# Attention, then a mixture of experts: other score banks and another order of the first six attention units

## What was changed

The two heads' scores get four possible bank pairs by name: units 0 and 1 keep theirs, unit 2 uses banks 6 and 7, and from unit 3 on odd units use banks 0-1 and even ones 2-3. Units 3 and 4 wait for the exponential of the unit whose bank they take over (units 0 and 1), units 0 to 2 for none. TensorE's program for units 0 to 5 is written out unit by unit. VectorE makes all four remainders of pair 0 ahead of the first merge; the roundings and remainders of pair 1 move one step later. The fills are products of 256 columns instead of 512: five at the start instead of three, two later instead of two and one, and they write bank 5. The memory cleared for them is half as large.

```diff
-    for name, cols in (("nb", 4), ("rs", 4 * QT), ("seg", E * QT), ("seg_e", E * QT), ("noise", E * NT), ("lgs", GL * NT),
+    for name, cols in (("nb", 8), ("rs", 4 * QT), ("seg", E * QT), ("seg_e", E * QT), ("noise", E * NT), ("lgs", GL * NT),
...
@@ -344,16 +344,23 @@
 
 
 
-        SC = [banks[:, 0:2, 0:2 * SEC], banks[:, 2:4, 0:2 * SEC]]
+        SC = [banks[:, 2 * i:2 * i + 2, 0:2 * SEC] for i in range(4)]
         flat = banks.rearrange("p b s -> p (b s)")
 
+        def score_banks(u):
+
+            return {0: 0, 1: 1, 2: 3}.get(u, (u + 1) % 2)
+
         def both(b, at):
 
             at += 2 * 512 * b
+            if b == 3:
+                lead = 512 + NS - P
+                return flat[:, at - lead:at - lead + 2 * (512 + NS)].rearrange("p (h s) -> p h s", h=2)[:, :, lead:lead + P]
             return flat[:, at:at + 2 * (512 + NS)].rearrange("p (h s) -> p h s", h=2)[:, :, 0:P]
 
-        OWN = [both(b, SEC) for b in range(2)]
-        PREV = [both(b, 0) for b in range(2)]
+        OWN = [both(b, SEC) for b in range(4)]
+        PREV = [both(b, 0) for b in range(4)]
         TP = [bank[4], bank[5]]
 
         def turned_out(u, count):
@@ -508,7 +515,7 @@
                 ins.then_inc(pool_step, 1)
                 pool.wait_ge(pool_step, done[0])
 
-            nc.gpsimd.memset(x_sb[:, 0, 0:4], 1.0).then_inc(spin_ready, 1)
+            nc.gpsimd.memset(x_sb[:, 0, 0:2], 1.0).then_inc(spin_ready, 1)
             for par in range(2):
                 nc.gpsimd.memset(v_sink[par][:], 0.0).then_inc(sinks_cleared, 1)
             nc.gpsimd.memset(ones1[:, 0:1], 1.0)
@@ -696,7 +703,7 @@
                                      scale=1.0 if piece % 2 else -SCALE).then_inc(qk_rounded, 1)
 
             def exp_step(u):
-                b, m = u % 2, u % 4
+                b, m = score_banks(u), u % 4
                 act.wait_ge(bias_ready, u + 1)
                 wait(act, probs_transposed, u - 3)
                 for hd in range(2):
@@ -739,10 +746,16 @@
                 exp_step(u + 1)
                 if u >= 4:
                     copy_xT(u - 4, 2)
-                if i + 1 < NP and t < 4:
+                if i == 0 and t > 0:
+                    for piece in (t - 2, t - 1):
+                        if piece == 0:
+                            act.wait_ge(q_loaded[1], 16)
+                            act.wait_ge(k_loaded[1], 16)
+                        round_qk(1, piece)
+                if 0 < i < NP - 1 and t < 4:
                     par1 = (i + 1) % 2
                     if t == 0:
-                        wait(act, scores_ready, QT * i)
+                        act.wait_ge(scores_ready, QT * i)
                         act.wait_ge(q_loaded[par1], 16 * ((i + 1) // 2 + par1))
                         act.wait_ge(k_loaded[par1], 16 * ((i + 1) // 2 + par1))
                     round_qk(par1, t)
@@ -874,7 +887,7 @@
 
             def merge(u):
 
-                b, t = u % 2, u % QT
+                b, t = score_banks(u), u % QT
                 dve.wait_ge(scores_ready, u + 1)
                 dve.sem_inc(units_begun, 1)
                 own, prev = OWN[b], PREV[b]
@@ -896,7 +909,7 @@
 
             def row_minima(u):
 
-                b = u % 2
+                b = score_banks(u)
                 dve.wait_ge(merged, merges[0])
                 V.tensor_reduce(rt["nb"][:, 2 * b:2 * b + 2], SC[b][:, :, SEC:2 * SEC], AX.X, ALU.min).then_inc(bias_ready, 1)
 
@@ -1044,8 +1057,8 @@
                 V.tensor_tensor(xT[:, 1], src, xT[:, 0].bitcast(fp32), ALU.subtract).then_inc(xT_ready, 1)
 
             V = nc.vector
-            qk_remainder(0, 0)
-            qk_remainder(0, 1)
+            for piece in range(4):
+                qk_remainder(0, piece)
             dve.wait_ge(masks_ready, 1)
             for u in range(0, PROBS, 2):
                 i, t = at_unit(u)
@@ -1053,12 +1066,15 @@
                 row_minima(u)
                 merge(u + 1)
                 row_minima(u + 1)
-                if u == 0:
-                    qk_remainder(0, 2)
-                    qk_remainder(0, 3)
+                if u == QT - 2:
+                    qk_remainder(1, 0)
+                    qk_remainder(1, 1)
+                if u == QT:
+                    qk_remainder(1, 2)
+                    qk_remainder(1, 3)
                 if u >= 4:
                     row_scales(u - 4)
-                if t > 0 and i + 1 < NP:
+                if t > 0 and 0 < i < NP - 1:
                     qk_remainder(i + 1, t - 2)
                     qk_remainder(i + 1, t - 1)
                 if u == PROBS - 3 * QT:
@@ -1278,22 +1294,22 @@
         def _(pe):
             T = nc.tensor
             pe.wait_ge(spin_ready, 1)
-            dense = x_sb[:, 0, 0:4].rearrange("p i h d -> p (i h d)")[:, 0:512]
+            dense = x_sb[:, 0, 0:2].rearrange("p i h d -> p (i h d)")[:, 0:2 * P]
 
             def fill(count):
 
                 for n in range(count):
-                    T.matmul(bank[7], dense[:, 0:P], dense, start=True, stop=True)
-
-            fill(3)
+                    T.matmul(TP[1][:, 0:2 * P], dense[:, 0:P], dense, start=True, stop=True)
+
+            fill(5)
             pe.wait_ge(consts_ready, 1)
 
             def scores(u):
                 i, t = at_unit(u)
-                b, par = u % 2, i % 2
+                b, par = score_banks(u), i % 2
                 if t % (QT // 2) == 0:
                     pe.wait_ge(qk_ready, 4 * i + (2 if t == 0 else 4))
-                wait(pe, probs_ready, u - 1)
+                wait(pe, probs_ready, u - 2 if u in (3, 4) else 0 if u < 3 else u - 1)
                 for hd in range(2):
                     for n, (a, b2) in enumerate(MM3):
                         d = slice(hd * D, (hd + 1) * D)
@@ -1348,24 +1364,29 @@
                 pe.wait_ge(counts_in, g + 1)
                 T.matmul(RANKS[g], ones[:], of_group("inc", g), start=False, stop=True).then_inc(ranks_ready, 1)
 
-            for u in range(0, PROBS, 2):
+            for u in range(3):
+                scores(u)
+            fill(2)
+            turn_probs(0)
+            scores(3)
+            turn_probs(1)
+            scores(4)
+            turn_probs(2)
+            values(0)
+            scores(5)
+            turn_probs(3)
+            values(1)
+            for u in range(QT, PROBS, 2):
                 scores(u)
                 scores(u + 1)
-                if u == 0:
-                    fill(2)
-                else:
-                    turn_probs(u - 2)
-                    turn_probs(u - 1)
-                if u == 2:
-                    fill(1)
-                if u >= 6:
-                    turn_x_back(u - 6)
-                    turn_x_back(u - 5)
+                turn_probs(u - 2)
+                turn_probs(u - 1)
+                turn_x_back(u - 6)
+                turn_x_back(u - 5)
                 if u == PROBS - 2:
                     rank_parts(0)
-                if u >= 4:
-                    values(u - 4)
-                    values(u - 3)
+                values(u - 4)
+                values(u - 3)
             turn_probs(PROBS - 2)
             turn_probs(PROBS - 1)
             values(PROBS - 4)
```

## The program it belongs to

```python
# q, k, v: (2, 8, 768, 64); n_sink 4; window 128
scores = scale * np.matmul(q, k.transpose(0, 1, 3, 2))
keep = is_sink | in_window            # 0 <= row - column < window
scores = np.where(keep, scores, -1000000000.0)
scores = scores - np.max(scores, axis=-1, keepdims=True)
a = np.exp(scores)
a = a / (np.sum(a, axis=-1, keepdims=True) + 1e-09)
attn_out = np.matmul(a, v)
# x: (1536, 512) <- attn_out; then
# noisy gates, best two of 8 experts: relu(x @ w1[e]) @ w2[e], weighted and summed
# then (h * tanh(softplus(h))) @ w_out with h = x @ w_in
```

## Where the time went without the edit

| what | value |
|---|---|
| time, median of 3 runs | 770.13 us (769.78 to 771.22) |
| profiled execution | 771.28 us, its span 769.5 us |
| TensorE (PE) busy over the span | 759.8 us, 99% |
| VectorE (DVE) / ScalarE (ACT) / GpSimd (POOL) busy | 508.8 / 284.6 / 312.8 us |
| PE busy, 0 to 5, 5 to 10, 10 to 15, 15 to 20 us | 3.47, 5.00, 4.16, 4.69 us |
| PE granted clock, every slice | 1.00 of full speed |

### Profiler output for the unedited kernel

The page is one execution under the profiler, slowest core; times in us unless marked ns, Lnnn a source line. Parts: engine busy times, 40 slices in busy tenths (PEclk is TensorE's granted clock), DMA queues, the critical chain, the costliest instruction groups (busy, mean ns, idle before and its releaser), DMA issues.

```text
span 769.5 us, 13278 instructions
## 1 busy us (share of the span) xinstructions
PE 759.8 (99%) x4238; PEld 626.1 (81%) x4239; DVE 508.8 (66%) x908; ACT 284.6 (37%) x595; POOL 312.8 (41%) x333
## 2 busy tenths in 40 slices
PE   8999999999999999999999999999999999999997
PEld 4888878888888888888888888877888888888886
DVE  5789975454545445454544445478999988888876
ACT  6988814121204003040040300355655555545443
POOL 5789839492915609247092918621110020000000
PEclk9999999999999999999999999999999999999999
DMA  5798436463622606326053624011110120010001
GB/s 187 237 300 269 146 84 190 151 204 99 223 92 98 202 31 209 114 72 228 27 189 112 213 89 124 28 55 29 29 55 1 55 56 1 0 55 1 1 1 55
DMA packets 49730, 82.93 MB, mean 108 GB/s; under 512 B 18320, under 2 KB 22480, under 8 KB 49680
## 3 DMA queue, kind: packets, MB, share of 16 engines
q1 hardware_dynamic: 31648, 33.90, 13.4%
q10 hardware_dynamic: 13600, 33.96, 13.3%
q0 software_dynamic: 4432, 14.43, 6.7%
HBM read 66.02 MB, written 16.26 MB: 107 GB/s over the span
## 4 chain that ended last, share of the span: by engine, by line
PE 90%; DVE 6%; ACT 2%; issue 1%; POOL 0%; DVEq 0%; ACTq 0%; POOLq 0%
PE bank L1459 22%; PE bank L1441 22%; PE bank L1515 14%; PE bank L1535 9%; PE bank L1540 4%; PE bank L1328 4%; PE bank L1425 4%; PE bank L1302 3%; PE bank L1311 2%; PE bank L1337 2%; PE bank L1418 2%; DVE recd L1220 1%; DVE nume L1222 1%; DVE nume L1254 1%; DVE recd L1218 1%
## 5 line engine op out<-in xcount | busy, mean ns | idle before, releaser
L601 POOL TENSOR_TENSOR wgt<-stage,wgt 128x1024 f32 (+1 forms) x64 | 151.4, 2408 | 101.7 <-ACT wgt L767 101.7
L1459 PE MATMUL bank<-wgt,hT 128*128 (+1 forms) x744 | 185.5, 398 | 0.0
L1441 PE MATMUL bank<-wgt,xT 128*128 (+1 forms) x732 | 179.6, 394 | 0.0
L1441 PEld LDWEIGHTS bank<-wgt,xT 128*128 128x128 f32 x732 | 135.1, 188 | 26.6
L1459 PEld LDWEIGHTS bank<-wgt,hT 128*128 128x128 f32 x744 | 135.2, 188 | 25.6
L767 ACT ACTIVATE wgt<-stage 128x1024 f32 (+1 forms) x64 | 61.6, 1046 | 253.7 <-PE bank L1459 251.6
L1515 PE MATMUL bank<-x2T,wgt 128*128 128x512 f32 (+1 forms) x588 | 138.6, 386 | 0.6 <-DVE nume L1222 0.5
L1515 PEld LDWEIGHTS bank<-x2T,wgt 128*128 128x128 f32 x588 | 108.5, 188 | 23.8 <-DVE nume L1222 1.8
L1535 PE MATMUL bank<-wgt,gT 128*128 128x512 f32 x384 | 97.5, 392 | 1.0 <-ACT gT L827 1.0
L1535 PEld LDWEIGHTS bank<-wgt,gT 128*128 128x128 f32 x384 | 71.3, 188 | 16.5 <-ACT gT L827 2.1
L1177 DVE TENSOR_SCALAR h<-bank 128x512 f32<-128x512 f32 x62 | 42.9, 691 | 62.0 <-PE bank L1441 61.8
(11 more groups left out here) (185 smaller groups left out, 998.9 us busy)
## 6 DMA issues: line engine op xcount, KB each, us to landing
stage<-in_moe_w ACTq DMA_DIRECT2D x48, 512.0 KB, 3.7
stage<-in_moe_w SPq DMA_DIRECT2D x16, 512.0 KB, 5.8
y_dram<-y_sb SPq DMA_DIRECT2D x31, 256.0 KB, 2.7
stage<-in_moe_w_in ACTq DMA_DIRECT2D x8, 512.0 KB, 4.7
stage<-in_moe_w_out ACTq DMA_DIRECT2D x8, 512.0 KB, 4.2
v_in<-in_v SPq DMA_DIRECT2D x8, 384.0 KB
out<-o_sb SPq DMA_DIRECT2D x12, 256.0 KB, 2.3
k_in<-in_k SPq DMA_DIRECT2D x7, 396.0 KB, 5.5
```

The source lines that it names most:

```text
L601: nc.gpsimd.tensor_tensor(cols(parity, 1, u * UNIT, UNIT), stage[:, u, :], cols(parity, 0, u * UNIT, UNIT).bitcast(fp32), ALU.subtract).th ...
L1441: ins = T.matmul(HA[half][:], xT[:, a, c, :], cols(par, b, c * F + half * 512, 512), start=c == 0 and n == 0, stop=c == NC - 1 and n == 2)
L1459: ins = T.matmul(YB[kk % 2][:], hT[:, a, c, :], cols(par, b, NC * UNIT + c * DM, DM), start=c == 0 and n == 0, stop=c == F // P - 1 and n ...
```

## A guess before measuring

The entry's dependent steps bound the start, with ScalarE the chain from 9.9 us: 9.9 + 4.4 + 1.0 = 15.3, eighth unit's scores 2.2 us earlier, perhaps 0.2 given back; 2.0 us taken, so 768.1 us, range 767.0 to 769.6.

## Measured

Run time stayed within half a per cent, down by 0.26%.

The changed kernel takes 768.85 us (median of 11 runs, 768.31 to 769.14), against 771.01 us for the kernel before in its 11 runs (769.78 to 771.36): 2.16 us less. The ratio is 0.9974, with a 95% interval of 0.9967 to 0.9982, or 1.4 to 2.5 us.

What follows compares the result with a forecast made beforehand.

Steps and rivals of the forecast that it cites:

- That a lead won in the entry lasts: TensorE is busy without a gap from 20 us, so a lead won by then should last to the end of attention.
- The start: first scores at 5.8 us, first merge 0.5 us earlier: At the kernel's start, five half-size fills take 4.5 us against 5.42; first scores at about 5.8, first merge gains 0.5.
- ScalarE is the chain from 9.9 us on, and its sixth exponential ends at 15.3: In the first units: some 1.1 us a unit, four units 4.4, two roundings about 1.0, ending at 15.3 us.
- The eighth unit's scores wait for that exponential: At the eighth unit: its scores come when the sixth exponential ends, 15.3 instead of 17.57 us, 2.2 us earlier.
- 0.2 us given back by roundings, loads and GpSimd's weights: After the sixth exponential: two more pair 1 roundings may cost 0.2 us; loads about 1.5 later, which GpSimd may feel.
- The third unit's banks: At the third unit: its scores no longer wait for the first exponential; no separate size given.
- The other side: TensorE's clock falls in a gap: Fewer fill columns: clock rises later or drops in a gap, ending at 771.8 us; slower by over 0.2% given 0.07.

Runs made afterwards that it cites:

- the seven other kernels: Seven follow-up kernels, six with a part of the changed kernel undone or reordered, one the kernel before with the new start alone; 768.93 to 770.25 us.
- four parts undone one by one: Changed kernel without the third unit's banks 769.76 us, with old fills 769.91, with TensorE's paired order 769.54, with two remainders behind the second row minimum 769.68.

## Looking back

### Why the prediction held, and which of its steps missed

The prediction's time came true, but part of that is luck: two of its steps were wrong and cancelled. The main cause of the 2.16 us is a lead of 2.45 us that TensorE has at the ninth unit's scores (18.50 us instead of 20.95) and still has, at 2.43 us, when the first expert slot begins (112.12 instead of 114.55). ScalarE's exponentials show where it arises. The first starts 1.10 us earlier (7.42 instead of 8.52), behind shorter fills. The third starts 2.52 us earlier (9.62 instead of 12.14): before, ScalarE made two roundings between the second and the third and then stood 0.46 us for a transposition that TensorE had put behind the fourth unit's scores. The fifth starts 3.04 us earlier (12.58 instead of 15.62). Then a new wait, for VectorE, takes 0.6 us back.

The parts of the change need each other. With shorter fills and early remainders alone, put into the kernel before, the lead was 0.71 us and the kernel gained 0.56. It was already 0.69 us at the first exponential and 0.70 at the third, so the early remainders added nothing: the third exponential still came behind a transposition. In the whole change the same two remainders at their old places cost some 0.7 us of the lead (1.07 less 0.4 of slow fills). With all but the shorter fills the lead was 1.07 us and the gain 0.99.

- **That a lead won in the entry lasts.** Right. TensorE has no gap in its records from 15 to 60 us in the changed kernel, and the lead changes by 0.02 us over 94 us; in the seven other kernels it changed by 0.2 us at most.
- **The start: first scores at 5.8 us, first merge 0.5 us earlier.** The scores came at 5.68 us, but not by the fills: these took 3.81 us instead of the 4.5 forecast, and TensorE then stood 0.60 us for a remainder of VectorE. The term for the merge was mis-sized: it began at 6.50 instead of 7.59 us, 1.09 us earlier. I had let the last remainder of the first pair end at 7.0 us; it ended at 6.58.
- **ScalarE is the chain from 9.9 us on, and its sixth exponential ends at 15.3.** The mechanism held: ScalarE was busy for 5.00 of 5 us between 10 and 15 us. The steps were near the sizes I took (1.07 us a unit against 1.1, 0.83 us for two roundings against 1.0), but the chain began at 9.25 us, and it ended at 14.54.
- **The eighth unit's scores wait for that exponential.** This step failed. The seventh unit's scores waited for VectorE's remainders of the second pair, for 1.28 us, until 14.78; the eighth unit's followed at once, at 15.17 us, when the exponential had already ended. That this is so near the 15.3 forecast is luck. The change had put those remainders behind the sixth row minimum, and the two took 0.81 and 0.80 us beside GpSimd's cuts, against 0.54 us for such a remainder at 5.46 us. The Trainium skill (SBUF — State Buffer, "Who interferes with whom") says that a VectorE instruction with two SBUF inputs contends with a GpSimd instruction that reads SBUF. The trace agrees: the remainder reads `q_in` and `qT`, the cuts read `pT`, and each of the two remainders began 0.01 to 0.02 us behind a cut. The chain that ended 0.8 us sooner than forecast and the wait that I did not see nearly cancelled, so that 2.2 us forecast at the eighth unit stand beside 2.40 measured there and 2.45 at the ninth.
- **0.2 us given back by roundings, loads and GpSimd's weights.** Not seen. GpSimd's first weight cast came at 26.95 us instead of 29.40, 2.45 us earlier like all the rest, though the loads of its weights were issued 1.48 us later, as forecast (19.36 instead of 17.88).
- **The third unit's banks.** I counted them among several causes without a price. With them taken away, and the third unit's scores behind the two short fills, the ninth unit's scores came 0.64 us later and the time was 769.76 us.
- **The other side: TensorE's clock falls in a gap.** It did not happen in the changed kernel's profile, whose granted clock is 1.00 in every slice, and its eleven runs lie within 0.83 us. But the mechanism is real and near. With TensorE's order in pairs of units, the engine stood 1.35 us and the granted clock fell to 0.50; two fills in that gap brought 1.06 us of the lead back. With the second pair's roundings at their old places three of ten runs took 770.8 to 770.9 us and the other seven 768.9 to 769.5.

The predicted 768.1 us lies 0.75 below the measured 768.85, because it was counted from the 770.13 us of the first three runs, while the kernel before takes 771.01 in the comparison; the forecast difference of 2.0 us stands beside 2.16.

### What to carry to other kernels

When the entry of a kernel is a latency chain and the bottleneck engine is dense behind it, a lead won in the entry can be kept nearly whole, and one mark (where the dense stretch begins) shows where it arose. The mark comes from one execution and can scatter by some 0.4 us, so it is read beside the medians and does not replace them. Parts of such a chain need not add up: the early remainders were worth nothing beside the old order and some 0.7 us beside the new one, so judge the parts together. The sums alone do not show this: four parts undone one by one lost 0.64 to 1.38 us each, 4.4 us in sum of a lead of 2.45, but without the 1.06 us of the clock's fall and 0.4 of slow fills 2.9 are left, which is within the scatter. After each wait taken out, look which engine ends the next one (here VectorE's remainders instead of ScalarE's exponentials), and check that the gaps left on TensorE do not bring its clock down.

### What the runs showed of the hardware

- After a gap of TensorE of 1.35 us, with the engine busy for all of the microsecond from 9 to 10 us before it, the granted clock fell from 1.00 to 0.50, 2.4 to 1.2 GHz, for about 3 us. After the changed kernel's gap of 1.28 us it did not, nor after one of 1.22 us in the kernel with the old fills. Whether the clock falls also differs between executions of one kernel. With the second pair's roundings at their old places seven of ten ran at a mean granted clock of 0.999 or more, and three at 0.997 or 0.998 and 1.8 us longer. With TensorE's order in pairs it was six and four, and the median of the four lay 0.6 us above that of the six.
- The speed of the first products varies too. The same ten fill instructions took 3.81 us in one kernel's profile and 4.64 in another's, and where they took 4.63 us or more the first exponential came 0.3 to 0.4 us later. The granted clock reads 1.00 in these rows in both. The Trainium skill (TensorE: Matmul & The Clock Gate, "What's actually happening") says that the point at which the clock rises differs from run to run; the lengths of the fills agree with that, though the rows of the granted clock do not show a rise. A mark read from one profile therefore carries some 0.4 us.
- A VectorE remainder took 0.54 us at 5.46 us and 0.81 us when it began just behind one of GpSimd's cuts. The order mattered: in the kernel before, a remainder that began at 12.23 us took 0.55 us, and the cut that began behind it, at 12.31, took 0.74 us, where cuts with no remainder beside them took 0.41.
